# Scores ahead of outputs in TensorE's shared slots: attention and two expert layers on one core

## The chip, the cores and the metric

The kernel runs on one core of one Trainium2 chip. The time is the device time of one execution in microseconds (us), the median of several runs. TensorE does the matmuls, VectorE, ScalarE and GpSimd the elementwise work, SyncE and GpSimd issue transfers.

## What is computed

Four batches, 8 heads, 576 positions of 64 values. Each head has two attentions: one over means of four neighbouring positions (144 x 144, its result repeated four times), and one over positions at a distance under 4. Their sum is the input x (2304 tokens x 512) of two layers:

```python
out_up = np.repeat(sm_attn(q_d, k_d, v_d), 4, axis=2)     # pooled attention
mask = np.abs(pos[:, None] - pos[None, :]) < 4
out_local = softmax(where(mask, scale * q @ k.T, -1e9)) @ v
x = (out_up + out_local) as (2304, 512)
h = x @ w_in                        # 512 -> 2048
x = elu(h) @ w_out                  # 2048 -> 512
y = (silu(x @ w_gate) * (x @ w_val)) @ w_out2   # 512 -> 1536 -> 512
```

## The kernel before

The attention is cut into 48 units: a group of 192 tokens and a pair of heads (128 partitions) each. The first four run in a prologue. All others are laid between the matmuls of the first layer. That layer runs in 112 steps: 7 tiles of tokens (the first two 192 tokens wide, "narrow", the rest 384, "wide") times 16 slices of its 2048 hidden values. TensorE's loop over steps s issues `pe_hidden(s + 2)` (12 matmuls, x times a slice of w_in, in three passes of high and low parts), `pe_slot(2 * s)`, `pe_accumulate(s)` (12 matmuls, the slice's contribution to the layer's output) and `pe_slot(2 * s + 1)`. The second layer follows after the last step.

A unit passes four slots, given by tables at the top of the file: scores (S_SLOT), normalisation on VectorE (NORM_SLOT), transposes (T_SLOT), outputs (O_SLOT). For units 8 to 15 these are 20 + 4k, + 3, + 5 and + 8; from unit 16 on, 56 + 4k, + 1, + 3 and + 4. All scores and outputs are in even slots, transposes in odd ones. S_AT, T_AT and O_AT_SLOT map a slot back to its unit.

`pe_scores(u)` waits for the queries and keys, for its PSUM bank (the copy probT_copied of the unit before on these banks) and in its middle for the pooled queries. It issues 6 matmuls of 64 x 64 weights with 70 columns moving (L347) and 2 with 144 columns (L354), the two heads on the two halves of the rows and of the columns. `pe_outputs(u)` waits for v's window, for the copied transposed probabilities of unit u and for its own bank (x_done of an earlier unit), then issues 6 matmuls with 118 x 64 weights and 64 columns moving (L378), and 6 with 48 x 64 weights and 48 columns (L388). Each of these matmuls in full precision shows as two records in the trace. `pe_transposes(u)` (L363) issues three transposes of 118 columns against an identity. The matmuls of the layers are L402, L403 and L404 in `three_passes`.

Each engine has its own queue, written in program order, and semaphores tie them. In an even slot VectorE (`dve_even_slot`) does `dve_output` (waits for outputs_done; L552, L556), then `dve_masked_max` (waits for scores_done; L529 to L535), then `dve_x_low` (L562) and the sums of keys and queries for the next unit (L511, L523). In odd slots it normalises (L540 to L547). Around these stand `dve_elu` (L591, L593) and `dve_g_low` (L598) of the layer. ScalarE in an even slot does `act_x_high` (L712) and `act_exps` (L694, L698), after it g_high (L732), and in odd slots the copy probT (L706). SyncE's slot (`sp_slot`) loads queries and keys of the unit after next once the scores are done, and then v's window once the outputs are done. GpSimd adds rows of v for later batches (L863, L865) behind outputs_done.

Of the kernel before, what the change touches and what calls it, by code (L numbers as in the profile page):

```python
# [46 lines left out]
def first_key(tile):  # L47
    return min(max(tile * QT - 3, 0), SEQ - WIN)
# [46 lines left out]
S_AT = {at: u for u, at in S_SLOT.items()}  # L95
# [7 lines left out]
def before_on_banks(u):  # L103

    if u < 6:
        return u - PROLOGUE
    return u - 2 if u <= PAIRED else u - 1
# [6 lines left out]
def pair_of(u):  # L114
    return u % PAIRS


def batch_of(u):
    return u // (PAIRS * THIRDS)


def third_of(u):
    return group_of(u) % THIRDS


def build(nc, qT, kT, v_rows, v_windows, w1, w2, wg, wv, w3, outT):
    ctx = ExitStack()
    with ctx:
# [75 lines left out]
        def bank_x(u):  # L204
            if u < PROLOGUE:
                return banks[(6, 2, 4, 0)[u]]
            return banks[2] if u < PAIRED and u % 2 == 1 else banks[6]
# [71 lines left out]
        def q_home(u):  # L279
            return q_first[:, u - 2, :] if 2 <= u < PROLOGUE else q_sb[:, u % 2, :]  # L280

        def k_home(u):
            return k_first[:, u - 2, :] if 2 <= u < PROLOGUE else k_sb[:, u % 2, :]
# [11 lines left out]
        def wait_qk(eng, u):  # L295
            if 2 <= u < PROLOGUE:
                eng.wait_ge(qk_first_loaded[u - 2], 32)
            else:
                eng.wait_ge(qk_loaded[u % 2], 32 * max(1, u // 2))
# [37 lines left out]
        def pe_scores(pe, u):  # L337
            a, p, j = batch_of(u), pair_of(u), third_of(u)
            x, q, k = bank_x(u), q_home(u), k_home(u)
            wait_qk(pe, u)  # L340
            if u >= PROLOGUE:
                pe.wait_ge(probT_copied, before_on_banks(u) + 1)
            for t in range(TILES):
                k0 = first_key(j * TILES + t)
                for half in range(2):
                    rows = slice(DH * half, DH * half + DH)
                    nc.tensor.matmul(x[rows, t * WIN:(t + 1) * WIN], q[rows, t * QT:(t + 1) * QT],  # L347
                                     k[rows, k0:k0 + WIN], start=True, stop=True)
            if j == 0:
                pe.wait_ge(k_pooled, a * PAIRS + p + 1)  # L350
            pe.wait_ge(q_pooled, u + 1)
            for half in range(2):
                rows = slice(DH * half, DH * half + DH)
                mm = nc.tensor.matmul(x[rows, LOC:SCORES], q_pool[rows, u % 2, :], k_pool[rows, p, :],  # L354
                                      start=True, stop=True)
            mm.then_inc(scores_done, 1)

        def pe_transposes(pe, u):
            x = bank_x(u)
            pe.wait_ge(ident_set, 1)  # L360
            pe.wait_ge(normed, u + 1)
            for t in range(TILES):
                mm = nc.tensor.transpose(x[0:CHUNK, t * P:(t + 1) * P], prob(u)[:, t * CHUNK:(t + 1) * CHUNK], ident[:, :])  # L363
            mm.then_inc(transposed_done, 1)

        def pe_outputs(pe, u):
            a, p = batch_of(u), pair_of(u)
            y, pT, v = bank_y(u), probT(u), vwin_home(u)
            pe.wait_ge(zero_rows_set, 2)
            wait_vwin(pe, u)  # L370
            pe.wait_ge(probT_copied, u + 1)
            if u >= PROLOGUE:
                pe.wait_ge(x_done, before_on_banks(u) + 1)

            for t in range(TILES):
                for half in range(2):
                    cols = slice(DH * half, DH * half + DH)
                    nc.tensor.matmul(y[cols, t * QT:(t + 1) * QT], v[:, t, cols],  # L378
                                     pT[:, t * P + half * QT:t * P + (half + 1) * QT], start=True, stop=True)
            if a == 0:  # L380
                pe.wait_ge(v_pooled if p < 2 else v_late_pooled, p % 2 + 1)
            else:
                pe.wait_ge(v_rows_added, 64 * POOL * a)
            for c in range(TILES):
                for half in range(2):
                    cols = slice(DH * half, DH * half + DH)
                    at = c * P + half * QT
                    mm = nc.tensor.matmul(y[cols, GROUP:GROUP + PQ], v_pool[:, a % 2, p, c, cols],  # L388
                                          pT[0:PK, at:at + PQ], start=(c == 0), stop=(c == TILES - 1))
            mm.then_inc(outputs_done, 1)  # L390

        def pe_slot(pe, at):
            if at in O_AT_SLOT:
                pe_outputs(pe, O_AT_SLOT[at])
            if at in S_AT:
                pe_scores(pe, S_AT[at])
            if at in T_AT:
                pe_transposes(pe, T_AT[at])

# [71 lines left out]
        def _(pe):  # L471
# [16 lines left out]
            for s in range(STEPS):  # L488
                if s + 2 < STEPS:
                    pe_hidden(pe, s + 2)  # L490
                pe_slot(pe, 2 * s)
                pe_accumulate(pe, s)
                pe_slot(pe, 2 * s + 1)
# [546 lines left out]
```

## Time and profile before

| | us |
|---|---|
| median of 3 runs | 1011.51 |
| lowest, highest | 1010.41, 1013.98 |
| profiled execution | 1011.04 |
| its span | 1009.2 |
| TensorE busy in it | 992.9 (98%) |
| VectorE busy | 448.0 (44%) |
| ScalarE busy | 342.1 (34%) |
| GpSimd busy | 100.5 (10%) |

The profile is one execution. Times in it are us from the span's start, unless marked ns. PE is TensorE's matmuls, PEld its weight loads, DVE VectorE, ACT ScalarE. The starts of matmuls are recorded and their ends are modelled, and matmuls overlap in the pipeline, so the text measures TensorE from start to start. L12 is line 12 of the kernel. A row of a timeline that ends in x12 merges twelve instructions of one kind; its start is that of the first, and its length runs to the end of the last.

### The profile page before, as it was taken

The page shows a single profiled execution, that of the slowest core. Times are in us where ns is not written, and L with a number is a line of the kernel's source. Part 1 is how long each engine was busy: PE and PEld are TensorE (multiplying, and loading weights), DVE is VectorE, ACT ScalarE, POOL GpSimd, SP SyncE. Part 2 cuts the span into 40 slices and gives each one's busy share as a digit, 9 for nine tenths or more (in the row PEclk, how much of TensorE's full clock was granted, in tenths as well). Part 3 has the DMA queues.
Part 4 walks back from the last instruction along what each step waited for, and adds up shares of the span by engine and source line. Part 5 has one row for each costly group of instructions (what it writes and reads, how often), then busy time and mean ns, then how long its engine had stood idle before and what let it go on. Part 6 is the DMA issues. An engine that isn't in the chain of part 4 may idle for free.

```text
span 1009.2 us, 17489 instructions
## 1 busy us (share of the span) xinstructions
PE 992.9 (98%) x6912; PEld 916.9 (91%) x6912; DVE 448.0 (44%) x1152; ACT 342.1 (34%) x953; POOL 100.5 (10%) x113
## 2 busy tenths in 40 slices
PE   6999999999999999999999999999999999999998
PEld 4888999999999999999999888888888888889997
DVE  7678756466555665555344223223222322322222
ACT  4565534344344443433345521212121221212112
POOL 3003430004000000000056600000000000000000
PEclk9999999999999999999999999999999999999999
DMA  9355531025111210200343400200020002001000
GB/s 229 99 165 123 116 54 54 26 69 103 26 38 35 81 35 26 68 26 6 121 126 115 153 1 1 67 9 1 1 76 1 1 1 75 1 1 38 1 1 37
DMA packets 44897, 55.66 MB, mean 55 GB/s; under 512 B 5736, under 2 KB 33224, under 8 KB 44816
## 3 DMA queue, kind: packets, MB, share of 16 engines
q1 hardware_dynamic: 38000, 51.00, 16.7%
q0 software_dynamic: 6816, 3.55, 2.6%
q8 instruction: 55, 0.90, 0.4%
q14 instruction: 26, 0.21, 0.1%
HBM read 45.08 MB, written 9.44 MB: 54 GB/s over the span
## 4 chain that ended last, share of the span: by engine, by line
PE 92%; DVE 2%; ACT 2%; DMA 1%; SPq 1%; POOL 1%; issue 1%; DVEq 0%; ACTq 0%
PE bank L402 29%; PE bank L404 28%; PE bank L403 28%; PE bank L378 2%; PE bank L388 2%; PE bank L347 1%; PE bank L363 1%; PE bank L354 1%; DMA v_raw<-v_rows 1%; POOL v_raw L848 1%; ACT weights L737 1%; ACT prob L698 0%; DVE weights L568 0%; SPq L916 0%; DVE g_sb L593 0%
## 5 line engine op out<-in xcount | busy, mean ns | idle before, releaser
L402 PE MATMUL bank<-x_hl,weights 128*128 128x464 f32 (+3 forms) x928 | 327.0, 352 | 0.3 <-DVE weights L568 0.3
L403 PE MATMUL bank<-x_hl,weights 128*128 128x464 f32 (+3 forms) x928 | 322.8, 348 | 0.0
L404 PE MATMUL bank<-x_hl,weights 128*128 128x464 f32 (+3 forms) x928 | 322.7, 348 | 0.0
L402 PEld LDWEIGHTS bank<-x_hl,weights 128*128 128x128 f32 x928 | 176.3, 190 | 11.9 <-DVE weights L568 1.6
L403 PEld LDWEIGHTS bank<-x_hl,weights 128*128 128x128 f32 x928 | 176.5, 190 | 10.2
L404 PEld LDWEIGHTS bank<-x_hl,weights 128*128 128x128 f32 x928 | 176.3, 190 | 10.3
L402 PE MATMUL bank<-g_hl,weights 128*128 128x384 f32 (+1 forms) x448 | 148.1, 331 | 0.9 <-DVE g_hl L598 0.9
L404 PE MATMUL bank<-g_hl,weights 128*128 128x384 f32 (+1 forms) x448 | 143.3, 320 | 0.0
L403 PE MATMUL bank<-g_hl,weights 128*128 128x384 f32 (+1 forms) x448 | 143.2, 320 | 0.0
L611 DVE TENSOR_TENSOR u_sb<-bank,u_sb 128x464 f32<-128x464 f32 (+1 forms) x60 | 38.3, 638 | 202.0 <-ACT u_sb L759 202.0
L759 ACT ACTIVATE u_sb<-bank 128x464 f32<-128x464 f32 (+1 forms) x60 | 33.4, 557 | 196.0 <-PE bank L404 196.0
L591 DVE TENSOR_SCALAR g_sb<-g_sb 128x384 f32<-128x384 f32 (+1 forms) x112 | 41.2, 368 | 129.8 <-ACT g_sb L728 129.7
L402 PEld LDWEIGHTS bank<-g_hl,weights 128*128 128x128 f32 x448 | 84.5, 189 | 9.8 <-issue 8.5
L761 ACT ACTIVATE u_hl<-u_sb 128x464 fp32r<-128x464 f32 (+1 forms) x60 | 35.3, 589 | 158.8 <-DVE u_sb L614 158.8
L402 PE MATMUL bank<-u_hl,weights 128*128 128x464 f32 (+1 forms) x240 | 89.1, 371 | 0.0
L404 PE MATMUL bank<-u_hl,weights 128*128 128x464 f32 (+1 forms) x240 | 89.0, 371 | 0.0
L403 PE MATMUL bank<-u_hl,weights 128*128 128x464 f32 (+1 forms) x240 | 88.9, 371 | 0.0
L728 ACT ACTIVATE g_sb<-bank 128x384 f32<-128x384 f32 (+1 forms) x112 | 49.6, 443 | 104.3 <-PE bank L404 104.0
L404 PEld LDWEIGHTS bank<-g_hl,weights 128*128 128x128 f32 x448 | 84.7, 189 | 0.0
L403 PEld LDWEIGHTS bank<-g_hl,weights 128*128 128x128 f32 x448 | 84.6, 189 | 0.0
L732 ACT ACTIVATE g_hl<-g_sb 128x384 fp32r<-128x384 f32 (+1 forms) x112 | 53.0, 473 | 67.6 <-DVE g_sb L593 67.6
L869 POOL TENSOR_TENSOR weights<-landing,weights 128x512 fp32r<-128x512 f32 x36 | 46.5, 1320 | 282.2 <-ACT weights L741 282.2
(89 smaller groups left out, 1047.8 us busy)
## 6 DMA issues: line engine op xcount, KB each, us to landing
landing<-w SPq DMA_DIRECT2D x44, 256.0 KB, 3.5
v_win<-v_windows SPq DMA_DIRECT2D x46, 105.0 KB
q_sb<-qT SPq DMA_DIRECT2D x46, 96.0 KB, 2.0
k_sb<-kT SPq DMA_DIRECT2D x14, 288.0 KB, 3.9
yT_scratch<-y_sb SPq DMA_DIRECT2D x20, 192.0 KB, 2.0
y_raw<-yT_scratch SPq DMA_DIRECT2D x4, 928.0 KB, 5.5
outT<-out_sb SPq DMA_DIRECT2D x16, 232.0 KB, 2.3
landing<-wg SPq DMA_DIRECT2D x12, 256.0 KB, 2.7
```

What stands on the lines that cost most here:

```text
L378: nc.tensor.matmul(y[cols, t * QT:(t + 1) * QT], v[:, t, cols], pT[:, t * P + half * QT:t * P + (half + 1) * QT], start=True, stop=True)
L388: mm = nc.tensor.matmul(y[cols, GROUP:GROUP + PQ], v_pool[:, a % 2, p, c, cols], pT[0:PK, at:at + PQ], start=(c == 0), stop=(c == TILES - 1))
L402: nc.tensor.matmul(out, w_hi, x_hi, start=first, stop=False)
L403: nc.tensor.matmul(out, w_hi, x_lo, start=False, stop=False)
L404: return nc.tensor.matmul(out, w_lo, x_hi, start=False, stop=last)
L591: nc.vector.tensor_scalar(g, g, 1.0, -1.0, ALU.min, ALU.add).then_inc(t_done, 1)
L611: nc.vector.tensor_tensor(u, gate[f % 2][:, 0:w], u, ALU.mult).then_inc(gs_done, 1)
L728: nc.scalar.activation(g_sb[:, s % 2, 0:n], hid[s % 2][:, 0:n], ACT.Exp).then_inc(e_done, 1)
L732: nc.scalar.activation(g_part(s, 0), g_sb[:, s % 2, 0:width1(s // NF1)], ACT.Copy).then_inc(g_hi_done, 1)
L759: nc.scalar.activation(u_sb[:, f % 2, 0:w], gate[f % 2][:, 0:w], ACT.Sigmoid).then_inc(sg_done, 1)
L761: nc.scalar.activation(u_hl[:, f % 2, 0, 0:w], u_sb[:, f % 2, 0:w], ACT.Copy).then_inc(u_hi_done, 1)
L869: nc.gpsimd.tensor_tensor(piece(n, 1), raw(n), piece(n, 0).bitcast(F32), ALU.subtract).then_inc(b_lo_done, 1)
```

## The change

In `pe_slot`, the scores are issued ahead of the outputs. The transposes stay last, and no other engine's program is changed. Only in slots that hold both does the order differ.

```diff
         def pe_slot(pe, at):
+            if at in S_AT:
+                pe_scores(pe, S_AT[at])
             if at in O_AT_SLOT:
                 pe_outputs(pe, O_AT_SLOT[at])
-            if at in S_AT:
-                pe_scores(pe, S_AT[at])
             if at in T_AT:
                 pe_transposes(pe, T_AT[at])
```

## Rows read from the trace of the kernel before

**Rows 1.** Page, part 1: busy time, share of the span, instructions.

```profile
PE 992.9 (98%) x6912; PEld 916.9 (91%) x6912; DVE 448.0 (44%) x1152; ACT 342.1 (34%) x953; POOL 100.5 (10%) x113
```

**Rows 2.** Who waited for whom, TensorE, 80 to 476: us, times, longest.

```profile
PE bank L378 <- ACT probT L706: 1.1, 1, 1.1
```

**Rows 3.** Groups, weight loads, 80 to 476: busy us, mean ns, idle before.

```profile
L347 PEld LDWEIGHTS bank<-k_sb,q_sb 64*64 64x64 f32 x468 | 19.9, 132 | 0.0
L378 PEld LDWEIGHTS bank<-probT,v_win 118*64 118x64 f32 x492 | 17.7, 137 | 10.1 <-issue 9.3
```

**Rows 4.** Timeline of TensorE, a wide shared slot: start, length, engine, line.

```profile
306.15 0.34 PE L404 MATMUL bank<-x_hl,weights 128*128 128x384 f32 x1
306.42 0.57 PE L378 MATMUL bank<-probT,v_win 118*64 118x64 f32 x12
306.92 0.49 PE L388 MATMUL bank<-probT,v_pool 48*64 48x48 f32 x9
307.19 0.27 PE L347 MATMUL bank<-k_sb,q_sb 64*64 64x70 f32 x1
307.19 0.28 PE L388 MATMUL bank<-probT,v_pool 48*64 48x48 f32 x3
...
308.02 0.44 PE L402 MATMUL bank<-g_hl,weights 128*128 128x384 f32 x1
```

**Rows 5.** Timeline of the weight loads in that slot.

```profile
306.42 0.43 PEld L378 LDWEIGHTS bank<-probT,v_win 118*64 118x64 f32 x12 [0.25 <-issue]
```

**Rows 6.** Timeline of TensorE, a narrow slot with scores alone.

```profile
53.91 0.27 PE L403 MATMUL bank<-x_hl,weights 128*128 128x192 f32 x1
54.02 0.27 PE L404 MATMUL bank<-x_hl,weights 128*128 128x192 f32 x1
54.22 0.59 PE L347 MATMUL bank<-k_sb,q_sb 64*64 64x70 f32 x12
54.64 0.41 PE L354 MATMUL bank<-k_pool,q_pool 64*64 64x144 f32 x4
54.98 0.36 PE L402 MATMUL bank<-g_hl,weights 128*128 128x192 f32 x1
```

**Rows 7.** Timeline of TensorE, a narrow slot with outputs alone.

```profile
57.64 0.27 PE L404 MATMUL bank<-x_hl,weights 128*128 128x192 f32 x1
57.84 0.57 PE L378 MATMUL bank<-probT,v_win 118*64 118x64 f32 x12
...
58.82 0.36 PE L402 MATMUL bank<-g_hl,weights 128*128 128x192 f32 x1
```

**Rows 8.** Single lines: length of one record in ns, least, median, most.

```profile
L354 PE MATMUL bank<-k_pool,q_pool x192: 281/283/500, 5.5 to 466.5; 64*64 64x144 f32 x192
...
L378 PE MATMUL bank<-probT,v_win x528: 222/222/271, 46.7 to 476.0; 118*64 118x64 f32 x176
```

**Rows 9.** Timeline of the weight loads, transposes in an odd slot.

```profile
303.71 0.42 PEld L363 LDWEIGHTS bank<-ident,prob 128*118 128x118 f32 x3
```

**Rows 10.** Timeline: VectorE's slot 24, then TensorE's slot 28.

```profile
85.52 0.20 DVE L552 COPY o_pool<-bank 128x48 f32<-128x48 f32 x1
...
89.58 0.57 PE L378 MATMUL bank<-probT,v_win 118*64 118x64 f32 x12 [1.06 <-ACT probT L706]
```

**Rows 11.** Timeline, slot 56 to slot 59: VectorE, then TensorE's transposes.

```profile
142.16 0.21 DVE L552 COPY o_pool<-bank 128x48 f32<-128x48 f32 x1
...
146.12 0.32 DVE L547 TENSOR_SCALAR prob<-prob,row_inv 128x144 f32<-128x144 f32 x1
...
146.77 0.49 PE L363 MATMUL bank<-ident,prob 128*118 128x128 f32 x3
```

**Rows 12.** Timeline, a wide shared slot: VectorE, then TensorE's transposes.

```profile
307.92 0.20 DVE L552 COPY o_pool<-bank 128x48 f32<-128x48 f32 x1
...
311.83 0.32 DVE L547 TENSOR_SCALAR prob<-prob,row_inv 128x144 f32<-128x144 f32 x1
...
314.46 0.38 PE L363 MATMUL bank<-ident,prob 128*118 128x128 f32 x2
```

## Prediction

> **What bounds the kernel now.** I read the top of the page first. TensorE is busy 98% of the span [rows 1], so a change to its queue counts in full wherever nothing else makes it wait. Next the view of who waited for whom, for TensorE alone, in the stretch 80 to 476 us in which outputs and scores share a slot: one wait of 1.1 us and no other [rows 2]. There the order of TensorE's own instructions sets the time. Then the groups of weight loads in that stretch, to count slots: 468 loads for the local scores and 492 for the local outputs [rows 3]. One unit issues 6 local matmuls of either kind and each shows as two records, so that is 39 units of scores and 41 of outputs. By the code O_AT_SLOT and S_AT share 39 slots: 24, 28, ... 48 (7 slots) and 56, 60, ... 180 (32 slots); slots 52 and 184 hold outputs alone. Nine of the 39 (24 to 48, 56 and 60) lie among steps whose accumulations are 192 columns wide, "narrow" below, the other 30 are "wide".
>
> Last the timeline of TensorE through one shared slot [rows 4], through a slot with scores alone [rows 6] and one with outputs alone [rows 7]. All are measured from start to start, since the ends are modelled. The pattern repeats: first output matmul to first accumulation is 1.60 us in every shared slot.
>
> **What the swap removes and adds on TensorE.** No instruction is added or taken away, only two blocks change places. Today's shared slot, wide: 306.15 to 306.42 is 0.27 from the last hidden matmul to the first output; 306.42 to 307.19 is 0.77 to the first score matmul, which starts together with the last three pooled-output records; 307.19 to 308.02 is 0.83 to the accumulation. Together 1.87 us [rows 4].
>
> The new slot, piece by piece:
> - Hidden to scores instead of hidden to outputs. In narrow steps both are 0.20 us (54.02 to 54.22, 57.64 to 57.84) [rows 6, 7]: no change. The wide one I keep at 0.27.
> - Scores block, alone: 54.22 to 54.98 is 0.76 until the next, larger matmul can start [rows 6].
> - Outputs block, alone: 57.84 to 58.82 is 0.98 until the accumulation starts [rows 7].
> - Sum after the first gap 0.76 + 0.98 = 1.74 against 1.60: +0.14 us a slot.
>
> Here I chose one thing. The 0.76 ends with the step from the last pooled score to a 128x128 matmul; in the new order the step is to a local output matmul, of 118 rows x 64 columns. The trace never shows this step (call it x), so I bound it. The last pooled score starts at 54.64 + 0.41 - 0.283 = 54.77 [rows 6, 8], so the scores run 0.55 us from first to last start, and the step to the accumulation took 0.21. Other steps between matmuls whose tiles differ in size: local outputs (118x64) to pooled outputs (48x64), 306.42 + 0.57 - 0.222 = 306.77 to 306.92, 0.15 us [rows 4, 8]; hidden (384 columns moving) to outputs, 0.27 [rows 4]. Between matmuls of one shape there is no such gap: twelve local outputs start within 0.35 us, 0.03 each. So x is 0.03 if this step costs nothing, 0.15 by the cheapest step between sizes, 0.21 by the step that leaves the same pooled score, 0.27 by the dearest. I take 0.21: same instruction ahead, same direction (to a larger tile). With x the slot changes by 0.55 + x + 0.98 - 1.60 = x - 0.07.
>
> What makes these steps dear is seen in the weight loads: the first load for the outputs starts at 306.42 with its own matmul, after 0.25 us idle [rows 5], while for the transposes, whose tile is about the full array, the load starts at 303.71 under the last accumulation [rows 9] and no gap appears. Waits don't explain it, since transposes have two waits ahead of them too. Now 128x128 > 118x64 > 48x64 and 64x64 > 128x128 is three steps between sizes; after the swap 128x128 > 64x64 > 118x64 > 48x64 > 128x128 is four. The step from pooled outputs to scores, which cost nothing and even overlapped, is lost. The Trainium skill (TensorEngine Tiling (Array Packing), Key Properties) states that changing the tiling mode, not just the tile, drains TensorE. The rows agree with that rule; it speaks against this change.
>
> **Count on the path.** Slot 24's share is hidden: in slot 28 TensorE waits 1.06 us for the copy of the transposed probabilities [rows 10], both orders need that copy (the scores by their bank, the outputs by their data), and VectorE, whose work leads to it, reached its slot-24 step only at 85.52, over 3 us after TensorE had finished there. 38 slots remain: 38 x 0.14 = 5.3 us. Bounds 38 x (0.03 - 0.07) = -1.5 and 38 x (0.27 - 0.07) = 7.6.
>
> **What the other queues see.** VectorE takes outputs first in a slot, then the scores' maxima, then the low half of x and the query sums; ScalarE's exponentials, g_high and probT copy stand behind these. After the swap outputs_done comes 0.76 us later (the scores block goes ahead), and scores_done 0.77 earlier, which is worth nothing as VectorE is still at the outputs. Where VectorE has been waiting for the outputs, its chain slips by about 0.76. Covers:
> - Wide: VectorE starts the output copy at 307.92, though the last output started at about 307.25; it was busy with elu. The new last output ends near 308.23, so the slip is about 0.3 to 0.4. The normalisation ends at 311.83 + 0.32 = 312.15 and the transposes that need it start at 314.46 [rows 12]: 2.3 us of cover. Nothing reaches TensorE.
> - Narrow, slots up to 48: the transposes come at S_SLOT + 5, a step later than in slot 56; 24 matmuls at 0.11 us (53.91 to 54.02) [rows 6] are over 2.6 us more of cover. Nothing.
> - Narrow, slot 56: here T_SLOT is S_SLOT + 3. VectorE copies at 142.16, released by the outputs; the normalisation ends at 146.12 + 0.32 = 146.44; the transposes start at 146.77 [rows 11]. Slipping by 0.76 the normalisation ends at 147.20, and the transposes, themselves 0.14 later, would be due at 146.91: 0.3 us of new wait, once.
>
> g_low and elu of later steps ride on the same slip. They are needed two accumulations later, over 3 us away even when narrow, and I cost them at nothing; without that cover it would be the slip itself. SyncE's slot first loads queries and keys (waits for scores_done, 0.77 earlier), then the window of v (waits for outputs_done, later, by 0.76 at most); each transfer is used a whole slot period (7 to 10 us) later, and TensorE shows no wait for one in this stretch [rows 2]. The first add of GpSimd's pooled rows waits for outputs_done too and slips equally; its results serve a later batch. Nothing for both.
>
> **The sum.** 5.3 + 0.3 = 5.6 us. The profiled execution took 1011.04 us (span 1009.2 and 1.8 around it), so 1011.04 + 5.6 = 1016.7. That execution lies 0.5 us under the median of the three timed runs; I keep the sum at its own time and let the range carry the 0.5.
>
> **The rivals.**
> - A, not slower: the step from scores to local outputs costs little. Half of the array's tiles are idle at the tail of the scores, and the output weights could be loaded under it. The break-even is x = 0.07; at x = 0.03 the time is 1011.04 - 1.5 + 0.3 = 1009.8, and all x up to 0.12 stay under 1013.3. For it: within 64x64 tiles the trace does show scores starting beside outputs [rows 4]. Against it: every step to another tile size costs 0.15 or more. In a sentence by itself: the Trainium skill (TensorE: Matmul & The Clock Gate, "Step-by-step: what each phase is for") says weight loads are pulled ahead of running matmuls when row groups don't conflict or the background buffer is the target, which is the rule by which A would come about; rows 5 show no load pulled ahead at a change of size. Chance 0.13.
> - B, slower still: the 0.76 slip of VectorE and ScalarE reaches TensorE in the nine narrow slots, 9 x 0.76 = 6.8 on top of 5.3, some 1023; if in a few only, from 1019. It needs cover under 0.76 us; I find that in slot 56 alone. Chance 0.07.
> - The forecast, x from 0.15 to 0.27: 38 x 0.08 + 0.3 = 3.3 to 38 x 0.20 + 0.3 = 7.9, thus 1014.4 to 1018.9. Chance 0.80.
>
> **Numbers.** 1016.7 as the forecast's own. The range 1013.4 to 1019.2 holds the forecast with the scatter of a median, and a small part of A and of B; about 0.18 is left out. A measurement of this kernel can tell 0.3% (3.0 us) from no change. Slower by more is the forecast and B less its lowest edge, 0.85; within it is A and that edge, 0.14; faster needs a gain twice A's bound, 0.01.
>
> **What would show it.** In the timeline of a shared slot: scores first, the first local output 0.76 us after the first score, the accumulation 1.74 after it, the slot 2.0 instead of 1.87. Weight loads of the outputs idle before each shared slot's outputs as well as before its scores. VectorE's output copy later by 0.3 (wide) or 0.76 (narrow), a wait of about 0.3 before the transposes near 147, and otherwise the same one wait of about 1 us near 89. I am wrong if the first output follows the last pooled score by under 0.1 us, or if a wait for ScalarE or VectorE recurs by slot.

## The result and the profile after

| | before | after |
|---|---|---|
| median of 7 runs, us | 1012.55 | 1017.71 |
| ratio, 95% interval | | 1.0052, 1.0039 to 1.0065 |
| profiled execution, us | 1011.04 | 1017.71 |
| its span, us | 1009.2 | 1015.9 |

The kernel got slower by 5.2 us by the medians; 1016.7 had been forecast. One of the seven runs after took 2473.52 us in a slow state; without it the median after is 1017.46, and the growth 4.9 us. The profiled executions differ by more, 6.7 us, and part of that is not the change's (below).

The page's first part, the kernel after, answers to [rows 1]: the share of TensorE is the same, but it is busy longer.

```profile
PE 1000.2 (98%) x6912; PEld 922.7 (91%) x6912; DVE 451.2 (44%) x1152; ACT 341.5 (34%) x953; POOL 101.9 (10%) x113
```

Timeline of TensorE after, a wide shared slot, the one that answers to [rows 4] (start, length, engine, line):

```profile
310.88 0.34 PE L404 MATMUL bank<-x_hl,weights 128*128 128x384 f32 x1
311.15 0.58 PE L347 MATMUL bank<-k_sb,q_sb 64*64 64x70 f32 x12
311.56 0.41 PE L354 MATMUL bank<-k_pool,q_pool 64*64 64x144 f32 x4
311.90 0.57 PE L378 MATMUL bank<-probT,v_win 118*64 118x64 f32 x12
312.40 0.55 PE L388 MATMUL bank<-probT,v_pool 48*64 48x48 f32 x12
312.89 0.44 PE L402 MATMUL bank<-g_hl,weights 128*128 128x384 f32 x1
```

From the hidden matmul to the first score 0.27 us, from the first score to the first output 0.75 to 0.76, from the first score to the accumulation 1.74; the slot is 2.01 instead of 1.87. The last pooled score starts at 311.56 + 0.41 - 0.283 = 311.69, so the step from scores to outputs, the x of the prediction, measures 0.21. It is 0.21 in all 39 shared slots. The overlap of scores with the last pooled outputs in [rows 4] is gone.

Timeline of the weight loads in that slot, which answers to [rows 5]:

```profile
311.14 0.44 PEld L347 LDWEIGHTS bank<-k_sb,q_sb 64*64 64x64 f32 x12 [0.25 <-issue]
...
311.90 0.43 PEld L378 LDWEIGHTS bank<-probT,v_win 118*64 118x64 f32 x12 [0.20 <-issue]
```

The loads for the outputs start with their first matmul after 0.20 us idle. None starts under the scores.

Three other places. The view of who waited for whom (TensorE, whole span; the first of the two rows was 1.1 us in two waits before), then the timeline of slot 56's outputs on VectorE, the normalisation behind them, and TensorE's transposes, answering to [rows 11]; then VectorE in the wide slot, answering to [rows 12]:

```profile
PE bank L363 <- DVE prob L547: 1.4, 3, 0.9
...
PE bank L347 <- ACT probT L706: 0.8, 1, 0.8
```

```profile
145.16 0.21 DVE L552 COPY o_pool<-bank 128x48 f32<-128x48 f32 x1 [0.74 <-PE bank L388]
...
149.09 0.31 DVE L547 TENSOR_SCALAR prob<-prob,row_inv 128x144 f32<-128x144 f32 x1
...
149.55 0.52 PE L363 MATMUL bank<-ident,prob 128*118 128x128 f32 x3 [0.24 <-DVE prob L547]
...
313.00 0.21 DVE L552 COPY o_pool<-bank 128x48 f32<-128x48 f32 x1 [0.28 <-PE bank L388]
```

VectorE now stands 0.74 us for the outputs in slot 56. The transposes start 0.52 us after the last accumulation matmul (149.03) where it was 0.11 (146.66 to 146.77): a new wait of 0.41, once. In the wide slot VectorE stands 0.28, and nothing reaches TensorE. The wait of slot 28 is now in front of the scores and 0.8 us instead of 1.1.

**Where the 6.7 us of span went.** I compare the start of the last hidden matmul before slot 24 (the first shared slot), slot 28, slot 56, slot 60 and slot 184 (the first slot after the last shared one):

| | before | after | growth since the row above |
|---|---|---|---|
| slot 24 | 80.80 | 82.29 | 1.49 |
| slot 28 | 88.25 | 89.87 | 0.13 |
| slot 56 | 140.86 | 143.10 | 0.62 |
| slot 60 | 149.03 | 151.84 | 0.57 |
| slot 184 | 475.42 | 482.12 | 3.89 |
| end of the span | 1009.2 | 1015.9 | 0.00 |

The 1.49 us before slot 24 lie in a stretch where both kernels issue the same instructions, so they are not the change's. The trace shows where they arise. At first the layer's 192-column matmuls start 0.21 us apart, the pace that in e11 below goes with the low granted clock; from some point on it is 0.11. Timeline of TensorE around that point, after:

```profile
40.56 0.41 PE L403 MATMUL bank<-x_hl,weights 128*128 128x192 f32 x1
40.77 0.41 PE L404 MATMUL bank<-x_hl,weights 128*128 128x192 f32 x1
...
41.34 0.27 PE L404 MATMUL bank<-x_hl,weights 128*128 128x192 f32 x1
41.44 0.27 PE L402 MATMUL bank<-g_hl,weights 128*128 128x192 f32 x1
```

In the four executions with the same program for TensorE up to there, the later the faster pace comes, the later slot 24 is reached: 35.1 and 79.92 (e5 below), 37.5 and 80.80 (before), 40.2 and 81.60 (e3), 41.3 and 82.29 (after). From slot 24 to slot 184 the change costs 399.83 - 394.62 = 5.21 us. That stretch is what I compare in the experiments, beside the times.

### The profile page after: what moved, and what is told of

Its sections match the earlier page's. It is cut to its first block, busy times and chain, and to the rows that moved or that the text cites. A ratio compares the mean times of both kernels' runs of the same rounds, so it can differ in the third digit from the quotient of the medians.

```text
span 1015.9 us, 17489 instructions
## 1 busy us (share of the span) xinstructions
PE 1000.2 (98%) x6912; PEld 922.7 (91%) x6912; DVE 451.2 (44%) x1152; ACT 341.5 (34%) x953; POOL 101.9 (10%) x113
## 4 chain that ended last, share of the span: by engine, by line
PE 92%; DVE 2%; ACT 2%; POOL 1%; SPq 1%; DMA 1%; issue 1%; DVEq 0%; ACTq 0%
PE bank L402 28%; PE bank L403 28%; PE bank L404 28%; PE bank L347 2%; PE bank L388 2%; PE bank L378 2%; PE bank L363 1%; PE bank L354 1%; POOL v_raw L848 1%; ACT prob L698 1%; ACT weights L737 1%; DMA v_raw<-v_rows 1%; DVE weights L568 0%; SPq L916 0%; DVE g_sb L593 0%
```

## The experiments

The theory: what costs is the number of steps between tile sizes of TensorE in a shared slot. The rivals: that scores ahead of outputs cost by themselves (lost overlap), or that VectorE's slip does it. "Slot" in the table is from the first attention matmul to the accumulation, wide slots; "stretch" is slot 24 to slot 184 of the profiled execution, minus the 394.62 of before.

| kernel | order | steps | slot, us | stretch | ratio, 95% |
|---|---|---|---|---|---|
| before | outputs first | 3 | 1.60 | 0 | 1 |
| after | scores first | 4 | 1.74 | +5.21 | 1.0052 (1.0039, 1.0065) |
| e1 | scores first | 3 | 1.59 | -0.68 | 1.0008 (0.9998, 1.0017) |
| e2 | outputs first | 4 | 1.74 | +4.81 | 1.0062 (1.0045, 1.0079) |
| e4 | outputs first | 5 | 1.89 | +10.88 | 1.0104 (1.0089, 1.0119) |
| e9 | outputs first | 3 | 1.59 | -0.73 | 0.9987 (0.9971, 1.0003) |
| e10 | scores first | 3 | 1.59 | -0.41 | 0.9996 (0.9985, 1.0007) |
| e11 | outputs first | 2 | 1.46 | -5.69 | 1.0002 (0.9984, 1.0019) |
| e12 | scores first | 2 | 1.45 | -6.09 | 0.9990 (0.9977, 1.0004) |
| e13 | outputs first | 3, then 2 | 1.46 | -4.72 | 0.9959 (0.9944, 0.9974) |

**e1: scores first, with one step taken away.** On the changed kernel the pooled outputs go ahead of the local ones, so that they follow the scores in 64-row tiles. In short, in words for the file's loops:

```diff
-            [6 local outputs, 118x64]
             [wait for pooled v]
             [6 pooled outputs, 48x64]
+            [6 local outputs, 118x64]
```

> Scores ahead of outputs as in the change, but inside the outputs the six pooled matmuls (48x64 weights) go ahead of the six local ones (118x64). A shared slot then has three steps between tile sizes instead of four: 128x128, 64x64 (scores and pooled outputs), 118x64, 128x128. Theory (the cost is the count of steps between tile sizes): first score to accumulation 0.55 + 0.05 + 0.33 + 0.15 + 0.35 + 0.15 = 1.58 us instead of 1.74, span about 5 us under the changed kernel's, time within 0.15% of before plus the 0.4 of the wait before the transposes near 149. Rival (scores ahead of outputs costs by itself, by the lost overlap or by VectorE's later start): 1.74 stays, time about 5 us over before.

Timeline of TensorE, e1, a wide shared slot:

```profile
308.47 0.58 PE L347 MATMUL bank<-k_sb,q_sb 64*64 64x70 f32 x12
308.89 0.28 PE L354 MATMUL bank<-k_pool,q_pool 64*64 64x144 f32 x1
308.90 0.25 PE L383 MATMUL bank<-probT,v_pool 48*64 48x48 f32 x1
...
309.56 0.57 PE L388 MATMUL bank<-probT,v_win 118*64 118x64 f32 x12
310.06 0.44 PE L402 MATMUL bank<-g_hl,weights 128*128 128x384 f32 x1
```

1.59 us: pooled outputs (L383 here) start 0.01 after the first pooled score, overlapped as scores and outputs were in [rows 4]. The cost of the swap is gone though the scores are still first. The wait near 149 stays (0.24 us by the view of waits, a gap of 0.52), as expected.

**e2: the old order, with one step added.** The same edit on the kernel before.

> The order before (outputs, then scores), but inside the outputs the pooled matmuls go first. A shared slot has four steps between tile sizes: 128x128, 48x64, 118x64, 64x64, 128x128. Theory (count of steps): first output to accumulation 0.33 + 0.15 + 0.35 + 0.15 + 0.76 = 1.74 us, as in the changed kernel, and time about 5 us over before; no new wait near 149, since the outputs still end first. Slots with outputs alone keep 0.98. Rival (the position of the scores costs): 1.60 and the time of before.

```profile
300.66 0.55 PE L383 MATMUL bank<-probT,v_pool 48*64 48x48 f32 x12
301.15 0.57 PE L388 MATMUL bank<-probT,v_win 118*64 118x64 f32 x12
301.64 0.59 PE L347 MATMUL bank<-k_sb,q_sb 64*64 64x70 f32 x12
...
302.40 0.44 PE L402 MATMUL bank<-g_hl,weights 128*128 128x384 f32 x1
```

1.74 us, and the time of the changed kernel, with outputs first. e1 and e2 together rule out that the place of the scores costs, beyond the one wait near 149.

**e3: the swap in the 30 slots after slot 60 alone.**

```diff
-            if at in S_AT:
+            if at > 60 and at in S_AT:
                 pe_scores(pe, S_AT[at])
             if at in O_AT_SLOT:
                 pe_outputs(pe, O_AT_SLOT[at])
+            if at <= 60 and at in S_AT:
+                pe_scores(pe, S_AT[at])
```

> The change in the 30 slots after slot 60 alone; slots 24 to 60 keep outputs first. Theory: 2.01 us in each of the 30, 30 x 0.13 = 3.9 us over before, no wait before the transposes near 149. Rival (the narrow slots carry a cost of VectorE's slip): the wide part is under half of the 5.2 us.

The stretch grew by 3.76 us (398.38), the ratio is 1.0035 (1.0023 to 1.0047), and the gap near 149 is not there. The cost adds up slot by slot: 30 slots carry 3.8, the other nine and the one wait the rest of 5.2, by single executions.

**e4: the old order with two steps added.** The local outputs of t = 0 go ahead of the pooled ones, those of t = 1 and 2 behind them.

> The order before, but the outputs are issued as local (t = 0), pooled, local (t = 1, 2), which makes five steps between tile sizes in a shared slot and four in one with outputs alone. Theory (each added step costs 0.12 to 0.15 over the 0.03 between like matmuls): first output to accumulation 1.84 to 1.86 us in shared slots, 0.98 + 0.12 = 1.10 with outputs alone; 39 x 0.25 + 5 x 0.12 = 10 us over before. Rival (a step's cost is hidden where matmuls are issue-bound): under 5 us.

```profile
269.40 0.34 PE L378 MATMUL bank<-probT,v_win 118*64 118x64 f32 x4
269.67 0.55 PE L388 MATMUL bank<-probT,v_pool 48*64 48x48 f32 x12
270.15 0.45 PE L393 MATMUL bank<-probT,v_win 118*64 118x64 f32 x8
270.53 0.59 PE L347 MATMUL bank<-k_sb,q_sb 64*64 64x70 f32 x12
...
271.29 0.44 PE L407 MATMUL bank<-g_hl,weights 128*128 128x384 f32 x1
```

1.89, a little over the 1.84 to 1.86 expected. Outputs alone take 1.13 instead of 0.98. So 0.15 us for each added step.

**e5: is the new wait near 149 VectorE's slip?** On the changed kernel VectorE takes the maxima before the outputs in even slots, and ScalarE the exponentials before the high half of x. One execution; in short, VectorE's part:

```diff
 def dve_even_slot:
+    if at in S_AT: dve_masked_max(...)
     if at in O_AT_SLOT: dve_output(...)
-    if at in S_AT: dve_masked_max(...)
```

> The changed kernel, and in even slots VectorE takes the scores' maxima before the outputs and ScalarE the exponentials before the high half of x. Tests the wait before the transposes near 149. Theory (it comes from VectorE standing at outputs_done before it gets to the scores): the gap there falls from 0.52 to the 0.11 of the other slots; shared slots stay at 1.94 and 2.01; span 0.4 us or so less, more if the wait in slot 28 shrinks too. Rival (ScalarE's later high half of x, or something else, holds TensorE): the gap stays, or a new wait for x appears ahead of the tile that starts in slot 28.

Timeline of TensorE, e5, before slot 28, then before the transposes of slot 59:

```profile
88.02 0.33 PE L402 MATMUL bank<-x_hl,weights 128*128 128x192 f32 x1 [0.59 <-DVE x_hl L562]
...
146.55 0.27 PE L404 MATMUL bank<-g_hl,weights 128*128 128x192 f32 x1
146.66 0.49 PE L363 MATMUL bank<-ident,prob 128*118 128x128 f32 x3
```

The gap near 149 (here 146.55 to 146.66) is 0.11 again, so the slip was its cause; both engines were reordered together, and the run does not tell VectorE's part from ScalarE's. The wait of slot 28 is gone too, but a wait of 0.59 for the low half of x has taken its place, as the rival said. Net, the stretch is 0.55 us shorter than after's, in single executions; the shared slots kept their 1.94 and 2.01.

**e7: does the step depend on what moves last?** On the changed kernel the pooled scores (144 columns) go ahead of the local ones (70). One execution.

> The changed kernel, with the two pooled score matmuls (144 columns moving) ahead of the six local ones (70 columns). It measures whether the step from scores to outputs depends on the columns that the last score matmul moves. Theory (a fixed part and the columns): 0.21 from the last score to the first output falls to 0.17 or 0.18, first score to first output 0.72 to 0.73, and slots with scores alone fall by as much; 39 x 0.03 = 1.2 us. Rival (fixed step): 0.76 stays.

```profile
167.08 0.46 PE L348 MATMUL bank<-k_pool,q_pool 64*64 64x144 f32 x4
167.38 0.54 PE L354 MATMUL bank<-k_sb,q_sb 64*64 64x70 f32 x12
167.84 0.57 PE L378 MATMUL bank<-probT,v_win 118*64 118x64 f32 x12
```

(Pooled scores are L348 here, local ones L354.) The last local score starts at about 167.38 + 0.54 - 0.22 = 167.70, 0.61 after the first by the trace's own starts, so the step is 0.15 instead of 0.21; but the scores themselves spread over 0.61 instead of 0.55, and the block stays at 0.76. The theory's small gain did not come: the rival's 0.76 stayed, though the step itself did change. The stretch is unchanged (399.81). The span, 1022.2, is longer by what happens before slot 24, which is reached at 88.15. The waits for pooled sums (7.4 us in the view of waits, four of them) all end by 11.77, and at the scores near 32 this execution is only 0.7 us behind after's. Most of the rest comes from 60 on, where the transposes wait longer (0.88 in after) and the granted clock falls right behind them; from 70 to 80 its mean is 0.75:

```profile
67.92 0.72 PE L363 MATMUL bank<-ident,prob 128*118 128x128 f32 x3 [1.57 <-DVE prob L547]
```

**e9 and e10: one tile size for both kinds of outputs.** Pooled outputs run over 118 rows, with v_pool zero in rows 48 to 117. Outputs are then one size; local to pooled is no step, but pooled outputs to scores is one. e9 has the order before, e10 the order after. It is three steps in both.

```diff
-        v_pool = ra("v_pool", [PK, 2, PAIRS, TILES, P], F32)
+        v_pool = ra("v_pool", [CHUNK, 2, PAIRS, TILES, P], F32)
...
-                                          pT[0:PK, at:at + PQ], start=(c == 0), stop=(c == TILES - 1))
+                                          pT[:, at:at + PQ], start=(c == 0), stop=(c == TILES - 1))
...
+            nc.gpsimd.memset(v_pool[:, :, :, :, :], 0.0).then_inc(zero_rows_set, 1)
```

> The order before, but the pooled outputs run over 118 rows, 70 of them zero rows of v_pool, so that local and pooled outputs have one tile size; one more memset on GpSimd at the start. Shared slot: 128x128, 118x64, 64x64, 128x128, three steps as before. Theory (steps between sizes count): a slot with outputs alone falls from 0.98 to 0.86; a shared slot is 0.86 + 0.76 = 1.62 (outputs to scores is now a step of its own), time within 0.15% of before. Rival (the 0.15 between local and pooled outputs is the wait for pooled v or the change of tensor): outputs alone stay at 0.98, shared slots at 1.60.

> The same padded kernel with the scores ahead of the outputs: 128x128, 64x64, 118x64, 128x128, three steps too. Theory: 0.76 + 0.86 = 1.62, as in the padded kernel with outputs first, so that the swap costs nothing but the wait near 149 (0.4 us); time equal to the padded kernel within 0.1%. Rival (scores first costs by itself): 0.14 a slot and 5 us over the padded kernel.

Timelines of TensorE, a wide shared slot of e9, then of e10:

```profile
241.83 0.57 PE L378 MATMUL bank<-probT,v_win 118*64 118x64 f32 x12
242.22 0.51 PE L388 MATMUL bank<-probT,v_pool 118*64 118x48 f32 x12
242.66 0.58 PE L347 MATMUL bank<-k_sb,q_sb 64*64 64x70 f32 x12
...
243.42 0.45 PE L402 MATMUL bank<-g_hl,weights 128*128 128x384 f32 x1
```

```profile
233.63 0.58 PE L347 MATMUL bank<-k_sb,q_sb 64*64 64x70 f32 x12
...
234.39 0.57 PE L378 MATMUL bank<-probT,v_win 118*64 118x64 f32 x12
234.78 0.51 PE L388 MATMUL bank<-probT,v_pool 118*64 118x48 f32 x12
235.22 0.44 PE L402 MATMUL bank<-g_hl,weights 128*128 128x384 f32 x1
```

In e9 the first pooled output follows the first local one by 0.39 instead of 0.50, with the wait for pooled v still between them: that gap of 0.15 was the change of size and not the wait. Outputs alone fell to 0.84. Both orders are 1.59 to 1.60 (0.02 to 0.03 under the estimate), and the swap, the same edit to the same lines, costs 0.32 us in the stretch, about the one wait near 149.

**e11 and e12: two steps.** Queries lie once per head, with zero rows for the other head, and scores run over 128 rows x 64 columns, in both orders.

```diff
-                    nc.tensor.matmul(x[rows, t * WIN:(t + 1) * WIN], q[rows, t * QT:(t + 1) * QT],
-                                     k[rows, k0:k0 + WIN], start=True, stop=True)
+                    nc.tensor.matmul(x[rows, t * WIN:(t + 1) * WIN], q[:, half, t * QT:(t + 1) * QT],
+                                     k[:, k0:k0 + WIN], start=True, stop=True)
```

> The padded kernel (pooled outputs over 118 rows), order before, and the scores padded too: queries lie once per head with zero rows for the other head, so that score matmuls run over 128 rows x 64 columns, the shape class of the outputs. A shared slot has two steps between tile sizes instead of three. One more transfer for the queries of each unit, a reduce over twice the queries on VectorE. Theory (steps count): the shared slot is 0.69 + 0.03 + 0.55 + 0.21 = 1.48 us from first to accumulation instead of 1.60, outputs alone 0.84, so 39 x 0.12 + 5 x 0.14 = 5.4 us under before, less up to 1 us for VectorE's longer reduces in the prologue. Rival (128-row score matmuls of the two heads no longer run beside each other, as they share the rows): scores grow by up to 0.3 us and the gain turns to a loss of 39 x 0.2 = 8 us.

> The same kernel as e11_one_size_outputs_first with the scores ahead of the outputs. Theory: two steps in either order, the same 1.48 us, and the time of e11 plus the 0.4 of the wait near 149. Rival (position of the scores costs by itself): 0.1 us or more a slot over e11.

The slots are 1.46 and 1.45, and the stretch is 5.7 and 6.1 us shorter than before's: no step between outputs and scores in either order. The two heads' scores kept their pace (a slot with scores alone takes 0.76 to 0.77, as before), so e11's rival, that they would no longer run beside each other, is out. Timeline of e12, a wide shared slot, TensorE and then the weight loads of its local outputs:

```profile
312.84 0.59 PE L349 MATMUL bank<-k_sb,q_sb 128*64 128x70 f32 x12
313.26 0.41 PE L356 MATMUL bank<-k_pool,q_pool 128*64 128x144 f32 x4
313.51 0.52 PE L380 MATMUL bank<-probT,v_win 118*64 118x64 f32 x12
...
314.29 0.44 PE L404 MATMUL bank<-g_hl,weights 128*128 128x384 f32 x1
...
313.38 0.50 PEld L380 LDWEIGHTS bank<-probT,v_win 118*64 118x64 f32 x12
```

Here a pooled score of 144 columns precedes a local output as in the changed kernel, but without a change of size: the output's weight load starts 0.13 us ahead of its matmul, and the step is 313.51 - (313.26 + 0.41 - 0.283) = 0.12 instead of 0.21. Against e10, where the scores run over 64 rows and that change of size remains, the scores block is 0.67 instead of 0.76 and the outputs block 0.78 instead of 0.83. So that change of size costs 0.09 at the step and 0.05 in the block behind it, 0.14 in all, and the rest of the 0.21 is there without it.

But the times equal before's, against expectation: slot 24 is reached at 91.03 and 90.70 instead of 80.80. (The profiled executions, 1015.57 and 1014.68 us, are over 2 us above these kernels' medians, 1012.99 and 1012.43, so the usual loss is smaller.) Busy time by engine from 30 to 80 us, before and then e11 (columns: stretch, length, busy us and instructions of PE, PEld, DVE, ACT, POOL, granted clock, share of DMA, GB/s):

```profile
30.00:80.00 50.00, 47.69 (x468) 43.92 (x468) 38.95 (x115) 29.38 (x97) 0.00 (x0) 1.00 0.49 153
```

```profile
30.00:80.00 50.00, 44.68 (x371) 41.80 (x371) 33.90 (x95) 25.35 (x81) 0.00 (x0) 0.83 0.37 111
```

TensorE issued 371 matmuls instead of 468, at a granted clock of 0.83, a mean over stretches at its two levels (2.4 and 1.2 GHz). Before's 1.00 leaves out its own slow part, since the record of the clock begins only at 36.1 and its matmuls are at the slower pace up to 37.5. In e11 the pace falls to 0.21 again three times: behind a wait of 1.98 us for g_low (ending at 37.83), and behind waits of 1.79 and 1.56 us of the transposes for VectorE (57.18 and 71.04), where before waits 0.86, 0.22 and 0.88 us and keeps its pace:

```profile
57.18 0.51 PE L365 MATMUL bank<-ident,prob 128*118 128x128 f32 x3 [1.79 <-DVE prob L550]
57.68 0.41 PE L404 MATMUL bank<-x_hl,weights 128*128 128x192 f32 x1
57.89 0.42 PE L405 MATMUL bank<-x_hl,weights 128*128 128x192 f32 x1
```

**e13: two steps where it is free.** Units 16 to 47 get the padded queries, the first 16 keep the old form; order before.

> The kernel of e11 (order before, one tile size for scores and outputs), but queries are laid out per head only for units 16 to 47; units 0 to 15 keep their 64x64 scores, one query transfer and short reduces, so the prologue should be as in the kernel before. Theory (e11 saved 0.14 in each shared slot and lost it again before slot 28, where VectorE ran later and TensorE's granted clock fell): the clock stays at 1.00 from 30 to 80, slot 28 is reached within 2 us of before, 32 slots of 1.46 instead of 1.60 give 4.5 us, 5 outputs alone at 0.84 give 0.7, together 5.2 us or 0.5% under before. Rival (e11's early loss comes from the zero memset on GpSimd or the padded outputs): slot 28 stays 8 to 10 us late and the time equals before.

```profile
306.32 0.57 PE L390 MATMUL bank<-probT,v_win 118*64 118x64 f32 x12
...
307.78 0.44 PE L414 MATMUL bank<-g_hl,weights 128*128 128x384 f32 x1
```

1.46 in 32 slots; median 1008.32 against 1013.03 of before, ratio 0.9959 (0.9944 to 0.9974): 0.4% faster than before, where the swap was 0.5% slower. Slot 28 is reached at 90.60 (2.35 us after before's, a little over the 2 expected), so neither the padding of the outputs nor the memset made e11's early loss. The clock was not quite as expected: 0.93 from 30 to 80, and e1, whose queries have the old form, shows 0.93 there too. Both have one low stretch, from 36.0 to 42.8 or 42.9, and it too lies at a wait for g_low of 1.98 us (0.68 to 0.96 in the runs without it). In all kept traces each fall of the clock ahead of slot 24 lies at a wait of TensorE of 1.37 to 1.98 us, in e1, e7, e11, e12 and e13. The waits and the low clock come together; no run parts them.

## Why the prediction was right

- **The step from scores to local outputs.** Put at 0.21, bounds 0.03 and 0.27; measured 0.21. The lower bound was too low: it came from outputs of 64 columns, and behind a pooled score of 144 columns even two matmuls of one size start 0.12 apart (e12). The sum of the two blocks seen alone, 0.76 + 0.98 = 1.74, came out to the hundredth, and the wide first gap stayed 0.27. That a wait is not what costs was argued from the transposes; e9 shows it, as the wait for pooled v stays and the gap goes.
- **Four steps instead of three.** Shown from both sides: e1 (scores first, three steps) costs nothing, e2 (outputs first, four) costs all. Over all kernels the slot is 1.46, 1.59 to 1.60, 1.74 and 1.89 with 2, 3, 4 and 5 steps. The Trainium skill (TensorEngine Tiling (Array Packing), Key Properties) says that TensorE drains when the tiling mode changes, not when only the tile does. The traces agree: each change of size costs 0.13 to 0.15 us, and a matmul in another tile of the same size follows without it (0.01 in e1).
- **The count, 38 x 0.14 = 5.3.** Slot 24's share was to vanish in slot 28's wait, and it did (the last hidden matmul before slot 28 comes 0.13 later, the wait there is 0.8 instead of 1.1 us, and from slot 24 to the first attention matmul of slot 28 it is 82.29 to 90.99, 8.70 us, against 8.78 before). The 31 slots from 60 on gave 3.89 us, 0.125 each instead of 0.14. The slot grew by 0.14, so the rest of a period (10.58 before, 10.70 after) shrank by about 0.015 in the mean; in about half of the wide periods it is 0.01 to 0.03 shorter, in the others it is the same. Why is open; over 38 slots it is the 0.5 us by which the term was too large.
- **VectorE's slip.** 0.76 at slot 56 and 0.3 to 0.4 in wide slots were forecast. Counted from the last hidden matmul, VectorE's copy starts 0.76 later in slot 56 (2.06 instead of 1.30) and 0.35 in the wide one (2.12 instead of 1.77); 0.74 and 0.28 of it is waiting. The new wait was put at 0.3 and is 0.41: the forecast let the transposes start when the normalisation ends, but they start 0.15 later (149.09 + 0.31 = 149.40 to 149.55), while the slip at the normalisation was 0.72 instead of 0.76. e5 shows the wait's cause. That the other covers hold is seen in the view of waits, which has no other new entry in the stretch.
- **Rival A** (no cost for the step) fell with x = 0.21 and with the weight loads of the outputs, which start with their own matmul and not under the scores. Its mechanism is seen where sizes stay the same: in e12 the outputs' weights are loaded 0.13 us ahead, and in e1 pooled outputs start beside pooled scores. **Rival B** fell: VectorE's slip reached TensorE in one narrow slot of nine.
- **The sum.** 5.6 forecast, 5.21 in the stretch and 5.16 by the medians: the count's 0.5 too much, the wait's 0.1 too little. The sum was set on one execution's 1011.04, below the medians of before, hence 1016.7 against 1017.71.

## What to carry to other kernels

Count the changes of tile size (rows and columns that a weight load covers; here 48 and 64 rows counted as one size, and 118 and 128 as another) in an instruction stream of small matmuls before moving blocks of it: blocks are cheap next to others of their size and cost 0.13 to 0.15 us at each change, which here, with TensorE busy 98% of the span, counted in full. A block's time seen alone, first start to the next block's start, adds up over an order that the trace has never shown, if a change of size parts the blocks (0.76 + 0.98 = 1.74 in the changed kernel); without one, the blocks overlap and take less than their sum (e12: 1.45, and 0.76 + 0.84 alone). Padding with zero rows to one size can be worth more than any order (e13), if what it adds to the other engines has cover there.

## What the runs showed beyond what was expected

- Score matmuls over 128 rows, half of them zero, cost no more than those over 64 (0.76 alone in e11 as in e9, at the same pace): two heads on two column halves ran beside each other as well as they did on two halves of rows and of columns.
- The step of 0.21 is not all change of size. With 70 columns last instead of 144 it is 0.15, and the scores spread over 0.06 more (e7); with 144 columns last and no change of size it is 0.12 (e12).
- Small waits early on can come with a larger loss. In e11, where TensorE waits 1.98, 1.79 and 1.56 us, its pace falls to 0.21 per 192-column matmul behind each of them, and slot 24 is reached 10 us late in the profiled execution. Even without such waits the start of the faster pace differs by 6 us between executions of one program (35.1 to 41.3), and slot 24 with it by 2.4 us.
